# RWKV attention with two expert layers: a first tile without an incoming state, a last tile without an outgoing one

### What does this kernel compute?

```
    for t in range(S):
        cur = np.einsum('bhd,bhe->bhde', u[None] * kt, vt)
        y[:, :, t] = np.einsum('bhd,bhde->bhe', rt, state + cur)
        state = wt[:, :, :, None] * state + np.einsum('bhd,bhe->bhde', kt, vt)
```

### What was edited?

Tile 0 no longer reads the state: its product with r, the copies and rescalings that only feed that product, the multiplication of the decays at the last level and the decay of the state all go, and the state is written by a copy in place of an addition. The last tile no longer makes one: the last rescaling of k, the last multiplication of the decays, the transposition of k and its copy back, the product of k and v, the decay and the addition go. The loop now runs over tiles 2 to 4, and tile 5 is written out behind it. The counts of the semaphores follow, and a few waits are replaced by others that are met at about the same place.

```
+                if not first_tile(a):
+                    for q in range(PAIRS):
+                        mm(ps_desk[:, q * 2 * D:(q + 1) * 2 * D], rD[j][:, q, :], state[:, b * PAIRS + q, :],
+                           start=(q == 0), stop=False)
...
             def k_token_major(a, duo, j):
+                if last_tile(a):
+                    return
...
             def state_update(a, duo, j):
+                if last_tile(a):
+                    return
...
-            with pe.Fori(2, TILES) as a:
+            with pe.Fori(2, TILES - 1) as a:
                 run_tile(a, duo_steps, part, end)
+            run_tile(TILES - 1, duo_steps, part, end)
...
             def copy_r_left(a, duo, j):
 
+                if first_tile(a):
+                    return
...
             def k_back(a, duo, j):
+                if last_tile(a):
+                    return
...
             def rescale_r_even(a, duo, level, j):
+                if first_tile(a) and level == LEVELS - 1:
+                    return
...
             def double_blocks(a, duo, level, j):
+                if level == LEVELS - 1 and (first_tile(a) or last_tile(a)):
+                    return
...
             def decay_state(a, duo, j):
+                if first_tile(a) or last_tile(a):
+                    return
...
             def add_to_state(a, duo, j):
+                if last_tile(a):
+                    return
...
+                    if first_tile(a):
+                        last = nc.vector.tensor_copy(s, u)
+                    else:
+                        last = tt(s, s, u, ALU.add)
...
+                if not (last_tile(a) and level == LEVELS - 1):
+                    tt(half(kT[b][:, :, :], h, 0), half(kT[b][:, :, :], h, 0), block_decay(b, h, 1), ALU.mult
+                       ).then_inc(k_scaled, 1)
...
+                if not (first_tile(a) and level == LEVELS - 1):
+                    new, old = r_rights(j, level, 1)
+                    tt(new, old, block_decay(b, h, 0, HEAD_ROWS[1]), ALU.mult).then_inc(r_odd_scaled, 1)
```

More of the change, by code:

```diff
@@ L227, in score, with first_tile, last_tile, r_nth @@
             return (duo * (LEVELS - 1) + level - 1) * 2 + j
+        def first_tile(a):
+            return isinstance(a, int) and a == 0
+        def last_tile(a):
+            return isinstance(a, int) and a == TILES - 1
+        def r_nth(a, duo, level, j):
+            if first_tile(a):
+                return step(duo, level, j) + 1 - 2 * duo
+            return step(duo, level, j) + 1 - B
+        def k_nth(a, duo, level, j):
+            return step(duo, level, j) + 1 - (2 * duo if last_tile(a) else 0)
+        def tot_nth(a, duo, level, j):
+            return r_nth(a, duo, level, j) - (2 * duo if last_tile(a) else 0)
         HEAD_ROWS = (slice(0, PAD), slice(PAD, P))
@@ L389, in load_duo @@
                     load_r(b, a)
-                    after(sp, u_taken, waits[b][1])
+                    after(sp, v_used if last_tile(a) and b // 2 else u_taken, waits[b][1])
                     load_v(b, a)
@@ L418, in _, with load_and_store @@
                 load_duo(waits, duo, 1)
[L419 removed]
+            def load_and_store(a, copied):
                 waits = load_waits(a)
[L421 removed]
                 load_duo(waits, 0, a)
@@ L465, in scores @@
                     return
-                n = step(duo, level, j)
                 h = 1 << level
-                after(pe, r_even_scaled, a, STEPS, n - 1)
-                after(pe, r_odd_scaled, a, STEPS, n - 1)
-                after(pe, k_scaled, a, STEPS, n - 1)
-                if level == 1:
+                after(pe, r_even_scaled, a, STEPS, r_nth(a, duo, level - 1, j))
+                after(pe, r_odd_scaled, a, STEPS, r_nth(a, duo, level - 1, j))
+                after(pe, k_scaled, a, STEPS, k_nth(a, duo, level - 1, j))
+                if level == 1 and duo and last_tile(a):
+                    after(pe, scores_used, a, SCORES, score(duo - 1, LEVELS - 1, j) + 1)
+                elif level == 1:
                     after(pe, u_taken, a, B, 2 * duo + j - 1)
@@ L487, in attended @@
                     after(pe, x_lo_done, a, KC, KC)
-                n = step(duo, LEVELS - 1, j)
-                after(pe, r_even_scaled, a, STEPS, n + 1)
-                after(pe, r_odd_scaled, a, STEPS, n + 1)
-                after(pe, r_left_copied, a, 2 * B, 2 * b + 2)
+                if not first_tile(a):
+                    after(pe, r_even_scaled, a, STEPS, r_nth(a, duo, LEVELS - 1, j))
+                    after(pe, r_odd_scaled, a, STEPS, r_nth(a, duo, LEVELS - 1, j))
+                    after(pe, r_left_copied, a - 1, 2 * B, 2 * b + 2)
                 after(pe, scores_used, a, SCORES, score(duo, LEVELS - 1, j) + 1)
                 after(pe, v_in[j], a, 16 * DUOS, 16 * (duo + 1))
-                for q in range(PAIRS):
-                    mm(ps_desk[:, q * 2 * D:(q + 1) * 2 * D], rD[j][:, q, :], state[:, b * PAIRS + q, :],
-                       start=(q == 0), stop=False)
+                if not first_tile(a):
+                    for q in range(PAIRS):
+                        mm(ps_desk[:, q * 2 * D:(q + 1) * 2 * D], rD[j][:, q, :], state[:, b * PAIRS + q, :],
+                           start=(q == 0), stop=False)
                 for q in range(PAIRS):
@@ L508, in k_token_major @@
                     pe.wait_ge(a_zeroed, 2)
-                after(pe, k_scaled, a, STEPS, step(duo, LEVELS - 1, j) + 1)
+                after(pe, k_scaled, a, STEPS, k_nth(a, duo, LEVELS - 1, j))
                 for q in range(PAIRS):
@@ L786, in _ @@
             run_tile(1, duo_steps, part, end)
-            with act.Fori(2, TILES) as a:
+            with act.Fori(2, TILES - 1) as a:
                 run_tile(a, duo_steps, part, end)
+            run_tile(TILES - 1, duo_steps, part, end)
             first_loads2()
@@ L865, in rescale_r_even @@
             def rescale_r_even(a, duo, level, j):
-                n = step(duo, level, j)
+                if first_tile(a) and level == LEVELS - 1:
+                    return
                 if level:
-                    after(dve, tot_done, a, STEPS, n - 1)
-                    after(dve, r_even_scaled, a, STEPS, n - 1)
+                    after(dve, tot_done, a, STEPS, tot_nth(a, duo, level - 1, j))
+                    after(dve, r_even_scaled, a, STEPS, r_nth(a, duo, level - 1, j))
                 else:
@@ L905, in take_scores @@
                     rows = slice(0, h)
+                    if first_tile(a):
+                        after(dve, scores_done, a, SCORES, score(duo, level, j) + 1)
                     nc.vector.tensor_copy(dst[rows, :, :, h:T].rearrange("p q o h -> p (q o) h"),
@@ L1051, in _ @@
             run_tile(1, duo_steps, part, end)
-            with dve.Fori(2, TILES) as a:
+            with dve.Fori(2, TILES - 1) as a:
                 run_tile(a, duo_steps, part, end)
+            run_tile(TILES - 1, duo_steps, part, end)
             for p in range(PARTS):
@@ L1174, in _ @@
             run_tile(1, duo_steps, part, nothing)
-            with pool.Fori(2, TILES) as a:
+            with pool.Fori(2, TILES - 1) as a:
                 run_tile(a, duo_steps, part, nothing)
+            run_tile(TILES - 1, duo_steps, part, nothing)
             for p in range(PARTS - 1):
```

45 lines of the change are left out of this document (21 added, 24 removed).

### What did one profiled run look like?

How to read it: one execution, slowest core, us unless ns; L and a number is a source line. 1 busy time by engine, 2 the same in 40 slices (tenths; PEclk the granted TensorE clock), 3 DMA queues, 4 the chain that set the end, 5 groups by cost and what they waited for, 6 DMA issues and landing times.

```text
span 1055.6 us, 17238 instructions
## 1 busy us (share of the span) xinstructions
PE 1010.7 (96%) x5760; PEld 884.7 (84%) x5760; DVE 630.4 (60%) x1083; ACT 251.6 (24%) x500; POOL 493.3 (47%) x548
## 2 busy tenths in 40 slices
PE   4778989899999999999999999999999999999998
PEld 4678988888888888888888888888788888888887
DVE  8978798987776877687787777444331312121221
ACT  1233312222122121312122212323331212121211
POOL 7655586767574756565756757121020201011111
PEclk9789999999999999999999999999999999999999
DMA  6533212303111221204030310211301010101000
GB/s 198 161 94 105 77 54 68 93 30 117 34 65 57 85 65 43 76 1 137 11 108 12 117 33 4 90 45 47 118 1 60 1 60 9 51 15 45 22 7 30
DMA packets 36216, 64.56 MB, mean 61 GB/s; under 512 B 4928, under 2 KB 22720, under 8 KB 36160
## 3 DMA queue, kind: packets, MB, share of 16 engines
q1 hardware_dynamic: 30288, 52.12, 15.4%
q10 hardware_dynamic: 5872, 11.80, 3.8%
HBM read 54.46 MB, written 9.44 MB: 61 GB/s over the span
## 4 chain that ended last, share of the span: by engine, by line
PE 84%; DVE 6%; POOL 5%; issue 3%; ACT 1%; DMA 0%; SPq 0%; POOLq 0%; DVEq 0%
PE ps_sc L477 9%; PE ps_acc L459 8%; PE ps_acc L461 8%; PE ps_acc L460 8%; PE ps_gate L459 6%; PE ps_val L459 5%; PE ps_val L461 5%; PE ps_gate L460 5%; PE ps_gate L461 5%; PE ps_val L460 5%; PE ps_desk L500 4%; PE ps_sc L460 2%; PE ps_sc L459 2%; PE ps_sc L461 2%; POOL kT L1119 2%
## 5 line engine op out<-in xcount | busy, mean ns | idle before, releaser
L477 PE MATMUL ps_sc<-rB,kT 128*128 128x128 f32 x1152 | 161.5, 287 | 25.8 <-DVE A L900 12.4
L477 PEld LDWEIGHTS ps_sc<-rB,kT 128*128 128x128 f32 x1152 | 154.9, 200 | 37.2 <-DVE rB L877 19.6
L1119 POOL TENSOR_TENSOR kT<-kT,wT 128x256 f32<-128x256 f32 x168 | 142.9, 851 | 86.0 <-PE ps_sc L477 58.1
L1184 POOL TENSOR_TENSOR h_lo<-h2f,h_hi 128x512 fp32r<-128x512 f32 x36 | 46.4, 1290 | 253.6 <-ACT h_hi L822 253.6
L1091 POOL TENSOR_TENSOR h_lo<-act_h,h_hi 128x512 fp32r<-128x512 f32 (+1 forms) x83 | 98.1, 1182 | 109.5 <-ACT h_hi L676 104.4
L1124 POOL TENSOR_TENSOR rB<-rB,wT 64x256 f32<-64x256 f32 x144 | 120.0, 833 | 11.3
L877 DVE TENSOR_TENSOR rB<-rB,wT 64x256 f32<-64x256 f32 x144 | 96.5, 675 | 37.8 <-PE ps_sc L477 28.4
L459 PE MATMUL ps_gate<-x_hi,wg_hi 128*128 128x512 f32 (+1 forms) x252 | 97.4, 386 | 7.7 <-DVE act_h L853 5.8
L676 ACT ACTIVATE h_hi<-act_h 128x512 fp32r<-128x512 f32 (+1 forms) x84 | 48.0, 571 | 227.9 <-DVE act_h L856 227.6
L900 DVE COPY_PREDICATED A<-mask,ps_sc 128x512 f32<-128x512 uint8 x120 | 98.7, 822 | 0.0
L672 ACT ACTIVATE act_h<-ps_gate 128x512 f32<-128x512 f32 (+1 forms) x84 | 45.0, 536 | 217.7 <-PE ps_gate L461 217.6
(11 more groups left out here) (135 smaller groups left out, 2071.8 us busy)
## 6 DMA issues: line engine op xcount, KB each, us to landing
kT<-in_k_channels SPq DMA_DIRECT2D x24, 256.0 KB, 3.5
wT<-in_w_channels SPq DMA_DIRECT2D x24, 256.0 KB, 4.0
rB<-in_r_channels SPq DMA_DIRECT2D x48, 128.0 KB, 2.7
kL<-in_k_tokens SPq DMA_DIRECT2D x24, 192.0 KB, 2.4
rL<-in_r_tokens SPq DMA_DIRECT2D x24, 192.0 KB, 2.5
vL<-in_v_tokens SPq DMA_DIRECT2D x24, 192.0 KB, 2.4
x_scratch<-x1s SPq DMA_DIRECT2D x6, 768.0 KB, 4.3
xn<-x_scratch SPq DMA_DIRECT2D x6, 768.0 KB, 4.3
```

The lines of the kernel that those rows point to most:

```text
L477: last = mm(ps_sc[:, j, q * T:(q + 1) * T], kT[2 * duo + j][:, q, :], rights, start=True, stop=True)
L1119: tt(half(kT[b][:, :, :], h, 0), half(kT[b][:, :, :], h, 0), block_decay(b, h, 1), ALU.mult).then_inc(k_scaled, 1)
```

### How long did it take before?

| what | us |
|---|---|
| median of three runs | 1058.18 |
| lowest and highest of them | 1057.73 and 1061.74 |
| span of the profiled execution, first to last instruction | 1055.6 |
| TensorE busy in the span | 1010.7 |
| VectorE busy | 630.4 |
| GpSimd busy | 493.3 |
| ScalarE busy | 251.6 |

### What was expected?

TensorE was taken to bound the last tile, VectorE tile 0's first duo and TensorE its second. 5.1 + 2.2 + 2.2 = 9.5 us took 1058.18 to about 1048.7 us; own range 1046.5 to 1050.5, wider 1045.3 to 1052.6.

### What happened to the run time?

The kernel now needs 0.98% less time.

The changed kernel takes 1051.6 us, the median of four executions (1048.95 to 1052.0), beside 1059.96 us, the median of four executions of the kernel before (1057.73 to 1062.26). The ratio is 0.9902, with a 95% interval of 0.9881 to 0.9924: 10.4 us less by the ratio, 8.1 at the least. A later repeat gave 1051.22 us and 0.9908 [0.9885, 0.9931]. The forecast was 1048.7 us and 9.5 us less. So the direction and the size of the difference came out. The absolute time is 2.9 us above the forecast: it lies outside the forecast's own range of 1046.5 to 1050.5 us, inside the wider range of 1045.3 to 1052.6 us, in the range of the rival of the clock (1050.5 to 1052.3 us) and at the edge of the first rival's (from 1051.6 us).

What follows compares the result with a forecast made beforehand.

Steps and rivals of the forecast that it cites:

- the rival of the clock: Tile 0: one or two more slow 4 us stretches cost 1.8 to 3.6 us, giving 1050.5 to 1052.3 us; chance 0.10.
- the first rival: Tile 0 gives little: only the last tile's 5.1 us plus up to 1.5 us, 1051.6 to 1053.5 us; chance 0.17.
- The last tile, forecast 5.1 us: Tile 5: three matmul groups leave a full TensorE, 2.54 us a duo, 5.1 us for two duos; other engines' savings nothing.
- the sentence that it would not wait: Tile 5: the second `attended` finds `add_y` done 0.46 us early, no wait counted; at most 0.6 us per duo.
- The rival that ends slower: Written-out tile 5 must be fetched: seven stalls on TensorE, 15.5 us, would outweigh 9.5 us by over 0.5%; chance 0.03.
- The normalisation stays behind the inverse root: Tile 0: the normalisation still idles behind the inverse root, hiding the removed decay, which counts as nothing.
- The rival of 12 to 14 us: VectorE was tile 0's whole bound, so decays and GpSimd's relief count too: 1044 to 1046 us; chance 0.08.
- Tile 0, forecast 4.4 us: Both duos of tile 0 save 2.2 us each, so tile 1 starts 4.4 us earlier with its inner timing kept.
- The first duo, "I take 2.2 us": Tile 0, first duo: VectorE's shorter list before `own_term` saves 2.2 us, TensorE in time; all reaches pass 0.
- The second duo, "I take 2.2 us": Tile 0, second duo: TensorE decides, giving 0.5 + 1.74 = 2.2 us from waits and two state products; VectorE follows.
- the prediction's own signs of being wrong: TensorE waiting for `add_y` in tile 5, longer clock 0.50 before 66 us, or TensorE waits without releaser behind the loop.
- The 2.6 us by which the median of the runs is above the span are outside what changes: Whole kernel: this 2.6 us stays, so span 1046.1 us becomes a median of about 1048.7 us.

Runs made afterwards that it cites:

- A later repeat: The changed kernel, unedited, run once more: 1051.22 us, ratio 0.9908 to the kernel before.
- the repeat of before: The kernel before, unedited, run again for a second trace: 1062.45 us, ratio 0.999.
- The first tile's half alone: The changed kernel with only tile 0's half; the last tile makes its state as before, in the loop: 1055.89 us, ratio 0.9952.
- the trace on record: Profiled execution of the kernel before that the prediction was worked out from, with an early pass 0: span 1055.6 us.
- the last tile's half alone: The changed kernel with tile 0 as in the kernel before; the last tile makes no state and is written out: 1057.98 us, ratio 0.9947.
- fillers: Added 480-column matmuls of identity and zeros in tile 0's first duo; nine in the changed kernel 1049.79 us, in the kernel before 1062.91 us.
- its stand-in: In the changed kernel, four 96-column matmuls of identity and zeroed state at the old place of tile 0's state product: 1054.27 us, ratio 0.9932.

### Why the prediction came out as it did

**The last tile, forecast 5.1 us: right, 4.9 us.** All six traces with this half off have 114.1 to 114.2 us; all eight with it on have 109.15 to 109.31. The three groups of matmuls left one for one. The missing 0.2 to 0.3 us are the two short waits for `add_y`, whose risk the prediction had named and put at up to 0.6 us a duo; the sentence that it would not wait was wrong by 0.13 and 0.15 us. GpSimd's, ScalarE's and VectorE's share came to nothing, as costed.

**The rival that ends slower (the straight code must be fetched): excluded**, by the run with only the tile written out, 0.9994 and 114.08 us. The Trainium skill (Runtime: NRT & Kernel Launch, section Instruction fetch mechanics) says that code in sequence is fetched ahead; these traces agree.

**The normalisation stays behind the inverse root: right.** From the end of the last `add_y` to the normalisation it is 60.34 - 58.79 = 1.55 us in the repeat of before and 53.54 - 51.99 = 1.55 us after. What VectorE lost between them only lengthened its idle time from 0.90 to 1.55 us. So the decays were worth nothing in the first duo, and in the second the idle time grew in the same way, from 0.91 to 1.55 us. The rival of 12 to 14 us falls with it. The copy of the state takes 0.72 us for its two instructions, as the addition did.

**Tile 0, forecast 4.4 us: the sum about right, and in part by luck.** The first tile's half alone measured 5.1 us by its ratio (3.1 to 7.0 by its interval). But no pair of traces shows 4.4 us. Against the trace that the prediction was worked out from, tile 0 ended 2.2 us earlier. Three other traces have tile 0 as before at the lower clock, and there it ended at 132.3 to 133.6 us, against 123.7 to 125.8 in four traces with tile 0 changed: about 8 us. The forecast lies between two cases that the prediction did not tell apart.

*The first duo, "I take 2.2 us".* Against the trace that it was worked out from, this term was 0.6 us (pass 0 began at 54.58 in place of 55.17). `add_y` was to come at 45.5 and came at 46.81. It did not wait for TensorE, whose product was there at 42.72 + 3.49 = 46.21. It was late by VectorE's own list: `own_term` (L981) stood idle for 0.89 us behind GpSimd's product (L1153), a wait that the prediction had put at nothing, and L988 took 1.17 us where it had taken 0.56. The lower clock cost only some 0.3 us more, between the two `add_y` (4.63 us in place of 4.34). Two of the four traces of the changed tile 0 have that wait for GpSimd. Against the three traces of before at the lower clock the term was larger: pass 0 began at 59.9 to 61.4 us there and at 54.3 to 56.0 in the four. The levels ahead of the tail differ from trace to trace as well, so the tail is better measured from the first copy into `A`: 17.5 to 18.1 us at the lower clock before, 14.1 in the trace on record, 13.2 to 14.5 with the change. So the term that failed is the 2.2 us of the first duo: it was 0.6 us against its own trace and about 4 to 5 us where the kernel before runs at the lower clock.

*The second duo, "I take 2.2 us".* It took 68.6 to 70.5 us in the four traces of the changed tile 0 and 71.6 to 73.2 us in four of before, 2.6 us less by their means. The size is right within the spread. One part of the reading was not: the idle time of VectorE behind GpSimd ahead of `own_term` was to shrink, and it grew from 1.04 to 2.05 us in all four:

```profile
110.64 0.55 DVE L981 TENSOR_REDUCE diag<-prod 128x8 f32<-128x384 f32 x1 [2.05 <-POOL prod L1153]
```

Of the prediction's own signs of being wrong, two came: TensorE waited for `add_y` in tile 5, and the stretch at a clock of 0.50 ahead of 66 us was longer than in the trace on record.

**Which engine decides tile 0.** The prediction had it as VectorE in the first duo and TensorE in the second. In the first duo of the kernel before it is VectorE when the clock is up and both by turns when it is down. How the gain divides is not settled. By the ratios over all executions TensorE's state product alone gave 0.4 us (0.9996, with an interval from 1.2 us more to 2 us less), all but that product gave, beside the last tile's 0.9947, 1.6 us (0.9932), and both together gave 4.1 to 5.1 us. That looks as if neither part were worth much alone, but the intervals of these gains are 1.6 to 3.3 us wide on either side. With executions of a mean clock of at most 0.985 alone the parts add up: 2.5 us for the product (1061.1 to 1058.6), 3.1 us for the rest (the last tile's half alone has 1056.4 and the changed kernel with the product put back 1053.3, six and three executions), and 6.2 us for both (1060.5 to 1054.3).

**The rival of the clock: not excluded.** The clock at 0.50 in the first duo comes and goes between executions. Of the 61 executions of the kernel before beside the experiments, seventeen had a mean granted clock of 0.987 or more, and their spans have a median of 1057.2 us; thirty had at most 0.982, and theirs is 1061.4. The correlation of clock and span is -0.83. So 4 us of this kernel's time go with it. That is shown as a correlation and by the repeat's trace, in which VectorE waits 0.97 + 2.09 = 3.1 us for TensorE where the trace on record has no wait; no run switched the clock on and off and nothing else. Whether the change makes the higher clock rarer is open. The ten executions of the changed kernel have 0.983 to 0.987, inside the 0.980 to 0.990 of before. But of all executions without fillers, 29 of 96 reached 0.987 where TensorE did the state product (or its stand-in) in tile 0, and 5 of 37 where it did not. A split as uneven as that comes by chance about once in fourteen times, so it is a hint and no more. The Trainium skill (TensorE: Matmul & The Clock Gate, section What's actually happening) says that activity releases the clock. The hint would agree with it; the trace with the small matmuls put back, at 0.50 from 48 to 62 us, shows that these were not enough in that execution.

**The absolute time, 2.9 us too low.** The step that failed is "The 2.6 us by which the median of the runs is above the span are outside what changes". Only 1.8 us lie around a span, in every execution. The other 0.8 us were the distance of the profiled execution from a median of three, and the median of three itself was low: over the 61 later executions the span has a median of 1060.4 us, so a time of 1062.1, and only one of the 61 has a shorter span than the 1055.6 of the trace. Taken off 1062.1, the forecast 9.5 us would give 1052.6, and the gain of 10.4 us by the ratio gives 1051.7, as measured. The pause of pass 6 is at most a small part of this, since it is in two traces of 14. One sum in the prediction is off as well: 5.1 us alone give 1053.1 us, and not the 1053.5 at which its first rival's range ends.

**What stays open.** Why the clock of the first duo is up in some executions and not in others, whether the state product has a part in it, how tile 0's gain divides between TensorE and VectorE, and the 1.7 to 1.9 us by which the second duo's length varies with tile 0 as before and with it changed. A kernel in which the tail of before runs at a held clock was tried and not reached.

### What carries over to other kernels?

Work taken out of a stage in which one engine is full is worth its own length, to 5% here, and can be read from the starts of neighbouring rows. In a stage where several engines wait for each other, a sum of the removed rows is no forecast: look at every wait that could become the last one, GpSimd's here. Before a sum is set against a trace, look at the granted clock in the stage and at the spread of the runs: where the clock changes between executions, one trace shows one of two bounds, and the same edit is worth different amounts under each. Compare executions of like clock with each other too, for a ratio over all of them mixes what the edit saves with how often each clock came.

### What did the runs show of the hardware that was not expected?

- Groups of matmuls with few columns took about twice as long at the lower clock: 16 records of 48 columns (eight matmuls) 3.5 us in place of 1.9, eight records of 96 columns (four matmuls) 1.9 to 2.0 in place of 1.03.
- TensorE's records fill all of 48 to 58 us in the repeat of before (30 and 21 records), and the granted clock stayed at 0.50 for all of it.
- The same two issues of a transfer on ScalarE's queue took 1.54 us each in one execution and 0.45 and 1.40 us in the repeat of the same kernel. A sigmoid behind them waited, and TensorE behind that.
- VectorE's reduction ahead of `own_term` waited for GpSimd 0.89 us in two traces of the changed first duo and not at all in two others, and 2.04 to 2.05 us in the second duo of all four, twice the 1.04 us of the kernel before, though GpSimd had less to do.
